# Output products of a first MLP over 384 columns instead of 256, in a Trainium2 kernel of attention and two MLPs

### What does this kernel compute?

```python
# q, k, v: (2, 8, 768, 64); 1536 tokens of width 512
scores = q @ k^T / sqrt(64) + ALiBi-like bias, kept where local (96) or global (8)
x  = softmax(scores) @ v                        # [1536, 512]

h    = x @ w_in                                 # first MLP, w_in [512, 1024]
e    = np.exp(h - h.max(-1))
solu = h * e / (e.sum(-1) + 1e-9)
ln   = (solu - mean) / np.sqrt(var + 1e-6) * g_ln
x2   = ln @ w_out                               # w_out [1024, 512]

h2  = x2 @ w1                                   # second MLP, w1 [512, 2048]
out = (max(h2, 0) + alpha * min(h2, 0)) @ w2    # w2 [2048, 512]
```

### What does the change do?

`down` runs over groups of three tiles (384 columns, four groups in place of six) and makes one set of 128 output rows at a time, all its 24 matmuls in one bank, the four sets taking two banks in turn. Each set has an eviction of its own, and set `m` waits for the eviction of set `m-2`. VectorE's and ScalarE's lists are reordered for groups of three: in a group VectorE takes `b_max`, `b_norm`, `b_solu`, `b_norm`, `b_norm` and then the rest, ScalarE puts the evictions between `b_ln` calls. `solu` has four buffers in place of two, `eb` two in other places. The up products run up to four tiles ahead of the transposes. Because `lnl` now lies where the third quarter of `w1` goes, that quarter is loaded and split late, with the last one, and the second MLP projects four blocks behind in place of three.

```diff
@@ -55,8 +55,13 @@
     PR = 6
     GT = 256
+    WIDE = 3
+    WT = WIDE * P
     TOK = B * S
     GROUPS = TOK // GT
+    BTILES = TOK // P
+    WIDES = TOK // WT
     KD = DM // P
     K1 = F1 // P
     K2 = F2 // P
...
@@ -67,7 +72,7 @@
     CPER = CT // GT
     CTILES = CT // P
     BLOCKS = CGROUPS * K2
-    LAG_D = 3
+    LAG_D = 4
     GRING = 4
     QUARTERS = 4
     QF = F2 // QUARTERS
...
@@ -174,11 +179,13 @@
                                   for n, name in enumerate(("dist", "keep", "fill")))
         g_key_i = at("g_key_i", XH + 12 * S, [P, S], i32)
-        lnh = at("lnh", WK, [P, K1, GT], f32r)
-        lnl = at("lnl", WK + 8192, [P, K1, GT], f32r)
-        eb = at("eb", M2 + 24576, [P, 2, F1])
-        solu = at("solu", M2 + 57344, [P, 2, F1])
+        lnh = at("lnh", WK, [P, K1, WT], f32r)
+        lnl = at("lnl", M2 + 16384, [P, K1, WT], f32r)
+        eb = [at("eb0", M2 + 28672, [P, F1]), at("eb1", WK + 12288, [P, F1])]
+        solu_at = at("solu", M2 + 49152, [P, 4, F1])
+        solu = [solu_at[:, (n + 2) % 4, :] for n in range(4)]
         gh, gl = ([at(f"g{part}{n}", WK + off + 2048 * k, [P, CT], f32r)
                    for n, off in enumerate((20480, 24576, 0, 4096))] for k, part in enumerate("hl"))
...
@@ -312,15 +319,16 @@
                              w1[:, QF * n:QF * (n + 1)].rearrange("(k p) n -> p k n", p=P)).then_inc(w1_in[n], 16)
             sp.wait_ge(x_ready, STEPS)
-            for n in range(QUARTERS - 1):
+            for n in range(QUARTERS // 2):
                 load_w1(n)
-            sp.wait_ge(h_done, 2 * GROUPS)
+            sp.wait_ge(h_done, BTILES)
             for n in range(PARTS):
                 load_weights(w2_raw, w2, w2_in, n)
-            sp.wait_ge(tr_done, 4 * GROUPS)
-            load_w1(QUARTERS - 1)
+            sp.wait_ge(tr_done, 2 * BTILES)
+            for n in range(QUARTERS // 2, QUARTERS):
+                load_w1(n)
             for g in range(CGROUPS):
                 for t in range(CTILES):
                     sp.wait_ge(ostg_ready, CTILES * g + t + 1)
...
-            for m in range(2):
-                split_x(1, m)
+            for g in range(1, GROUPS // B):
+                for m in range(2):
+                    split_x(g, m)
             for n in range(K1):
                 split_out(n)
-            for g in range(GROUPS // B - 1, GROUPS):
-                if g == GROUPS // B:
-                    pool.wait_ge(x_ready, STEPS)
-                if g >= 2:
-                    for m in range(2):
-                        split_x(g, m)
-            for n in range(QUARTERS - 1):
-                split_w1(n)
-            for g in range(GROUPS - 1):
-                pool.wait_ge(x2_evac, 2 * (g + 1))
+            pool.wait_ge(x_ready, STEPS)
+            for g in range(GROUPS // B, GROUPS):
                 for m in range(2):
                     split_x(g, m)
+            for n in range(QUARTERS // 2):
+                split_w1(n)
+            def split_x2(g):
+                pool.wait_ge(x2_evac, KD * -(-GT * (g + 1) // WT))
+                for m in range(2):
+                    split_x(g, m)
+            EARLY = GT * GROUPS - WT
+            for g in range(EARLY // GT):
+                split_x2(g)
             for f in range(K1):
                 if f < K1 - 1:
                     pool.wait_ge(wo_free, f + 1)
                 else:
-                    pool.wait_ge(x2_done, 2 * GROUPS)
+                    pool.wait_ge(x2_done, KD * WIDES)
                 split_w2(f)
-            pool.wait_ge(x2_evac, 2 * GROUPS)
-            for m in range(2):
-                split_x(GROUPS - 1, m)
-            pool.wait_ge(x2_done, 2 * GROUPS)
+                if f == 3:
+                    pool.wait_ge(x2_done, KD * WIDES)
+                    split_w1(2)
             for f in range(K1, K2):
                 split_w2(f)
                 if f == K1 + 1:
-                    split_w1(QUARTERS - 1)
+                    split_w1(3)
+            for g in range(EARLY // GT, GROUPS):
+                split_x2(g)
         @block.tensor
         def _(pe):
...
-            def ln_transposes(g, t):
-                pe.wait_ge(ln_ready, 2 * g + t + 1)
+            def ln_transposes(n):
+                pe.wait_ge(ln_ready, n + 1)
                 for c in range(2):
-                    wait(pe, lnl_ready, 2 * (2 * g + t) + c - 1)
-                    for n in range(4):
-                        last = nc.tensor.transpose(trps[c][:, P * n:P * (n + 1)],
-                                                   solu[:, t, P * (4 * c + n):P * (4 * c + n + 1)], ident[:, :])
+                    wait(pe, lnl_ready, 2 * n + c - 1)
+                    for i in range(4):
+                        last = nc.tensor.transpose(trps[c][:, P * i:P * (i + 1)],
+                                                   solu[n % 4][:, P * (4 * c + i):P * (4 * c + i + 1)], ident[:, :])
                     last.then_inc(tr_done, 1)
             def down(g):
-                pe.wait_ge(lnl_ready, 4 * g + 4)
-                for n in range(2):
+                for m in range(KD):
+                    wait(pe, x2_evac, KD * g + m - 1)
                     for kk in range(K1):
-                        if g == 0 and n == 0:
+                        if m == 0 and kk % 4 == 0:
+                            pe.wait_ge(lnl_ready, 2 * WIDE * (g + 1) - 1 + kk // 4)
+                        if m == 0 and g == 0:
                             pe.wait_ge(wo_ready, kk + 1)
-                        for m in (n, n + 2):
-                            if n == 0 and kk == 0:
-                                wait(pe, x2_evac, 2 * g + m // 2 - 1)
-                            for w, y in ((woh, lnh), (woh, lnl), (wol, lnh)):
-                                last = nc.tensor.matmul(x2ps[m // 2][:, GT * n:GT * (n + 1)],
-                                                        w[:, kk, P * m:P * (m + 1)], y[:, kk, :],
-                                                        start=(kk == 0 and w is woh and y is lnh),
-                                                        stop=(kk == K1 - 1 and w is wol))
-                            if n and kk == K1 - 1:
-                                last.then_inc(x2_done, 1)
-                        if n and g == GROUPS - 1 and kk < K1 - 1:
+                        for w, y in ((woh, lnh), (woh, lnl), (wol, lnh)):
+                            last = nc.tensor.matmul(x2ps[m % 2][:, 0:WT], w[:, kk, P * m:P * (m + 1)], y[:, kk, :],
+                                                    start=(kk == 0 and w is woh and y is lnh),
+                                                    stop=(kk == K1 - 1 and w is wol))
+                        if m == KD - 1 and g == WIDES - 1 and kk < K1 - 1:
                             last.then_inc(wo_free, 1)
+                    last.then_inc(x2_done, 1)
             pe.wait_ge(ident_ready, 1)
             def keep_busy(n):
...
+            up(2)
             pe.wait_ge(p0_evac, STEPS)
             pe.wait_ge(p1_evac, STEPS)
-            ln_transposes(0, 0)
-            up(1, 0)
-            up(1, 1, parts=range(0, 2))
-            ln_transposes(0, 1)
-            up(1, 1, parts=range(2, 4))
+            ln_transposes(0)
+            up(3)
+            ln_transposes(1)
+            up(4)
+            up(5)
+            ln_transposes(2)
+            up(6)
             pe.wait_ge(x_ready, STEPS)
             down(0)
-            for g in range(1, GROUPS - 1):
-                for t in range(2):
-                    ln_transposes(g, t)
-                    up(g + 1, t)
-                down(g)
+            for n in range(WIDE, BTILES - WIDE):
+                ln_transposes(n)
+                if n + 4 < BTILES:
+                    up(n + 4)
+                if n % WIDE == WIDE - 1 and n // WIDE < WIDES - 2:
+                    down(n // WIDE)
             def hidden(n):
...
-            ln_transposes(GROUPS - 1, 0)
-            pe.wait_ge(solu_done, 2 * GROUPS - 1)
+            pe.wait_ge(solu_done, BTILES - 1)
             hidden(0)
-            ln_transposes(GROUPS - 1, 1)
+            down(WIDES - 2)
+            ln_transposes(BTILES - 3)
             hidden(1)
-            down(GROUPS - 1)
-            pe.wait_ge(solu_done, 2 * GROUPS)
+            ln_transposes(BTILES - 2)
+            pe.wait_ge(solu_done, BTILES)
             hidden(2)
+            ln_transposes(BTILES - 1)
+            hidden(3)
+            down(WIDES - 1)
             for n in range(LAG_D, BLOCKS + LAG_D):
                 if n < BLOCKS:
                     hidden(n)
...
-            def b_x2(g):
-                for m in range(2):
-                    act.wait_ge(x2_done, 2 * g + m + 1)
-                    nc.scalar.activation(xT[:, 2 * m:2 * m + 2, GT * g:GT * (g + 1)],
-                                         x2ps[m].rearrange("p (k n) -> p k n", k=2), ACT.Copy).then_inc(x2_evac, 1)
+            def b_x2(g, m):
+                act.wait_ge(x2_done, KD * g + m + 1)
```

(246 more changed lines are left out.)

### Where does the old version spend its time?

One profiled execution on the slowest core, in us unless ns is written; L12 is line 12 of the kernel. 1 busy time (PEld: TensorE's weight loads), 2 busy tenths in 40 slices (PEclk: granted clock), 3 DMA queues, 4 the chain that ended last, 5 costly groups with the idle time before them and its releaser, 6 DMA issues.

```text
span 491.6 us, 8561 instructions
## 1 busy us (share of the span) xinstructions
PE 483.9 (98%) x3320; PEld 412.7 (84%) x3320; DVE 259.6 (53%) x690; ACT 142.8 (29%) x363; POOL 181.8 (37%) x256
## 2 busy tenths in 40 slices
PE   8999999999999999999999999999999999999997
PEld 7778877889999999989888888888888888888885
DVE  7989976676757575761543443344334333433340
ACT  4878873424323232331111111121111112111112
POOL 4689996999991303034999100000000000000000
PEclk9999999999999999999999999999999999999999
DMA  6887651330000000461000000020000002000002
GB/s 193 258 226 223 174 186 45 141 117 2 1 0 1 1 1 1 147 227 55 0 1 0 2 0 0 1 85 1 0 1 0 0 2 86 1 0 2 0 0 87
DMA packets 17212, 27.92 MB, mean 57 GB/s; under 512 B 1489, under 2 KB 8209, under 8 KB 17169
## 3 DMA queue, kind: packets, MB, share of 16 engines
q1 hardware_dynamic: 16352, 26.95, 17.2%
q10 hardware_dynamic: 816, 0.39, 0.3%
HBM read 24.20 MB, written 3.15 MB: 56 GB/s over the span
## 4 chain that ended last, share of the span: by engine, by line
PE 85%; DVE 5%; POOL 5%; ACT 3%; issue 2%; DVEq 0%; ACTq 0%; POOLq 0%
PE bank L680 27%; PE bank L662 26%; PE bank L560 12%; PE bank L587 12%; POOL pr L414 3%; PE bank L519 2%; ACT pr L709 2%; PE bank L502 2%; PE bank L572 2%; PE bank L485 1%; PE bank L600 1%; POOL wil L375 1%; DVE sb L1005 1%; DVE den L1013 1%; DVE stats L1073 1%
## 5 line engine op out<-in xcount | busy, mean ns | idle before, releaser
L1153 DVE TENSOR_SCALAR gw<-bank,acol 128x512 f32<-128x512 f32 x48 | 36.0, 750 | 158.5 <-PE bank L662 158.5
L861 ACT ACTIVATE gh<-gw 128x512 fp32r<-128x512 f32 x48 | 30.4, 633 | 216.3 <-DVE gw L1155 216.3
L662 PE MATMUL bank<-xh,w1h 128*128 128x512 f32 x192 | 74.9, 390 | 0.0
L662 PE MATMUL bank<-xh,w1l 128*128 128x512 f32 x192 | 74.7, 389 | 0.0
L662 PE MATMUL bank<-xl,w1h 128*128 128x512 f32 x192 | 74.7, 389 | 0.0
L680 PE MATMUL bank<-w2h,gh 128*128 128x512 f32 x192 | 74.7, 389 | 0.0
L680 PE MATMUL bank<-w2l,gh 128*128 128x512 f32 x192 | 74.7, 389 | 0.0
L680 PE MATMUL bank<-w2h,gl 128*128 128x512 f32 x192 | 74.7, 389 | 0.0
L587 PE MATMUL bank<-lnh,woh 128*128 128x256 f32 x192 | 54.4, 283 | 0.2 <-issue 0.2
L587 PE MATMUL bank<-lnh,wol 128*128 128x256 f32 x192 | 54.3, 283 | 0.0
L587 PE MATMUL bank<-lnl,woh 128*128 128x256 f32 x192 | 54.3, 283 | 0.0
(11 more groups left out here) (99 smaller groups left out, 816.3 us busy)
## 6 DMA issues: line engine op xcount, KB each, us to landing
w_raw<-in_moe_w_in SPq DMA_DIRECT2D x4, 1024.0 KB, 7.6
w_raw<-in_moe_w_out SPq DMA_DIRECT2D x4, 1024.0 KB, 9.5
vw<-in_v SPq DMA_DIRECT2D x8, 384.0 KB
out<-ostg SPq DMA_DIRECT2D x12, 256.0 KB, 2.1
qT<-in_q SPq DMA_DIRECT2D x7, 384.0 KB, 4.1
kT<-in_k SPq DMA_DIRECT2D x7, 384.0 KB, 5.0
wi_raw<-in_moe_w_in SPq DMA_DIRECT2D x4, 512.0 KB, 4.5
wo_raw<-in_moe_w_out SPq DMA_DIRECT2D x4, 512.0 KB, 4.6
```

The lines of the kernel that those rows point to most:

```text
L662: last = nc.tensor.matmul(gps[n % 4], w[:, q, kk, P * c:P * (c + 1)], x, start=(kk == 0 and w is w1h and x is hi), stop=(kk == KD - 1 and ...
L861: nc.scalar.activation(gh[n % GRING][:, :], gw[:, n % 2, :], ACT.Copy).then_inc(gh_ready, 1)
L1153: nc.vector.tensor_scalar(dst, src, 0.0, acol[:, f:f + 1], ALU.min, ALU.mult).then_inc(gneg_done, 1)
```

### How long did it take before?

| | before |
|---|---|
| median of 3 runs | 493.89 us (493.41 to 493.9) |
| time of the profiled execution | 493.41 us |
| span of the profiled execution | 491.6 us |
| TensorE busy | 483.9 us (98%), 3320 matmuls |
| VectorE busy | 259.6 us (53%) |
| ScalarE busy | 142.8 us (29%) |
| GpSimd busy | 181.8 us (37%) |
| TensorE clock granted | full speed in all 40 slices of the span |

### What was predicted before the run?

TensorE, busy 98% of the span, was taken as the bound. Two waits, 5.6 us, less 2.5 us from wider matmuls made 3.1 us more: 496.9 us, range 494.4 to 499.2.

### What happened to the run time?

Slower: a run takes 1.1% more time than it did.

The changed kernel takes 499.25 us (497.99 to 499.57, 4 runs) against 493.88 us before: a ratio of 1.0106, 95% interval 1.009 to 1.0121, so 5.4 us slower. The profiled execution took 499.09 us, with a span of 497.3 us (491.6 before).

A forecast was written before the change was run, and what follows sets the result against it.

The forecast's parts named there:

- The cause: Output products of the first MLP: wider matmuls save 2.5 us, but waits for set 1's eviction add 5.6 us; slower, chance 0.78.
- The wait: First two groups of `down`: TensorE reaches set 3 after 12.5 us and waits 2.8 us, twice, 5.6 us.
- a chain of 15.3 us: First two groups: max, norm, ln, exponential, solu, norm, ln and eviction on VectorE and ScalarE take 15.3 us before set 3.
- VectorE takes `b_max` before the norm that starts the chain: VectorE's list: the norm comes only after `b_max`, 1.22 us, of the tile whose `up` ends just as `down` starts.
- the third and fourth groups would not wait: Last two groups of `down`: no wait, as the norm starts during a `hidden` block, or evictions precede any norm.
- the second MLP's weights come in time: Second MLP: its first weights and splits were thought to come early enough; no time was added.
- The gain: First MLP's output matmuls: 576 x 0.120 = 69.1 us become 384 x 0.173 = 66.6 us, 2.5 us less.
- The clock: Set 3 after each wait: the forecast had no term for a lower clock, only the waits of 5.6 us.
- The sum: Whole kernel: 5.6 us of waits less 2.5 us gained, 3.1 us more, 496.9 us.

### Why was the prediction right in direction and cause, and short in size?

**The cause.** The prediction said that the wider output products run faster, and that TensorE loses more than that, twice, waiting for one eviction on ScalarE. That is what happened. In the first two of the four groups, the fourth set of 128 output rows needs the bank of the second set. ScalarE's list has the second set's eviction behind `b_ln` of a tile that VectorE has not yet normalised. With that one eviction moved ahead of `b_ln`, and nothing else changed, the kernel took 490.64 us in place of 499.25. The change, done in this order, would have been 3.2 us faster than the kernel before.

**The wait: right.** Predicted were a chain of 15.3 us from the end of the last `up` to the eviction, against 12.5 us of TensorE's work on the first three sets, and so two waits of 2.8 us. In the trace the chain ran from 122.02 to 137.09 us, 15.1 us; TensorE had 12.5 us of work; the two waits were 2.6 us each, 5.2 us in all. The durations came from rows of the kernel before, and the order from reading the three engines' lists side by side. The reading that VectorE takes `b_max` before the norm that starts the chain was confirmed too: with the norm put ahead, the kernel took 490.52 us, although ScalarE's order stayed as it was. ScalarE and VectorE here served their lists strictly in order: ScalarE sat idle for 5.4 us before that `b_ln`, with the bank of the second set full for all but the first 0.3 us of it, and VectorE for 1.8 us before that `b_max`, with the norm next in its list. The Trainium skill states this as a rule ("PSUM — Partial Sum Buffer", section "Engine vs sequencer instructions": the queues of these engines are strict FIFO), and the trace agrees, with the eviction at 136.6 us of a set that TensorE had ended by 130.4. That the third and fourth groups would not wait, and that the second MLP's weights come in time, was right as well: TensorE shows no such wait.

**The gain: right, a little small.** The line through 0.120 us a matmul for 256 columns and 0.227 us for 512 gave 0.173 us for 384; an undisturbed group of 96 matmuls took 16.67 us, 0.1736 us each. Predicted were 2.5 us less. With the waits gone the kernel gained 3.2 us; 0.5 us of the rest is a wait of a transpose for `b_lnl` that the kernel before had and that this order no longer shows.

**The clock: missing.** The step that failed is the price of the wait, "waits 2.8 us, twice: 5.6 us". It counted only the standstill. Behind each one the granted clock fell to the lower level of 1.2 GHz (0.54 and 0.60 of full speed in the two stretches after the first), and ten or so of the set's 24 matmuls started 0.32 us apart where 0.17 is usual: the first ten after the first wait, and ten from the fifth on after the second. That made the fourth set 6.00 and 6.03 us long in place of 4.17, 3.7 us more. When TensorE was given transposes to do during the wait, so that the fourth set started at the same time, the clock stayed full, the set took 4.39 and 4.41 us, and the kernel 496.38 us. So the standstill, and not the wider products, brought the clock down, and of the 3.7 us about 3 are the clock's: 3.2 by the lengths of the sets and the spans of the two traces (497.3 and 494.1 us), 2.9 by the medians. The Trainium skill describes such a pattern for waits on transfers ("TensorE: Matmul & The Clock Gate", section "HAM oscillation — how this bites in real kernels"): a wait lets the clock fall, and the work after it starts slow. Here the wait was on another engine; that the clock falls behind a wait and the next work starts slow, the trace shows too, with the 0.54 and 0.32 us above.

**The sum.** By the medians, the wider products without a wait gain 3.2 us (493.88 to 490.64), the two waits at full clock cost 5.7 us (490.64 to 496.38), and the low clock costs 2.9 us (496.38 to 499.25): 5.4 us slower. Predicted were 2.5 us gained, 5.6 us of waits and nothing for the clock: 3.1 us slower, given as 496.9 us (the terms make 497.0). So the waits by themselves were priced rightly, and the time missed by only 2.4 us, less than the clock cost, because the gain had been put 0.7 us too low; that part is luck. The measured 499.25 us lies just outside the upper end of the predicted range, 499.2. One execution of the changed kernel took 497.99 us, with a mean granted clock of 0.997 where the others had 0.993. Worked out from these means, about 3 us of it ran at the lower level, and about 7 us of the others (an estimate), as if only one of its two standstills had brought the clock down; no trace of that execution was kept, so this is not shown. Whether a shorter wait in place of this one would also have cost clock was not tried.

### What carries over to other kernels?

When a group grows or an eviction is split into parts, write down for every buffer that TensorE takes again what stands ahead of its eviction in the evicting engine's list, and add up that chain from its true start, here a max that waits for the last product; an eviction that is due early must not stand behind work that another engine delivers late. Price a wait of TensorE as the standstill plus the slow matmuls that may follow: here each 2.6 us of waiting made its group 4.4 to 4.5 us longer. Where the wait can't be removed, harmless work for TensorE during it can keep the clock, as 24 transposes did here; but taking the wait away, by moving one eviction ahead, was worth three times as much (8.6 us against 2.9).

### What did the runs show of the hardware?

In the profiled execution of the changed kernel a standstill of 2.6 us was followed by ten or so matmuls of 384 columns at the lower clock, 1.2 GHz, both times. With 24 transposes done in that time, the granted clock stayed full. After the first the low clock was there at once (0.32 us from start to start), after the second four matmuls still ran 0.17 to 0.18 us apart before it fell. In the kernel before, TensorE's longest wait behind its start (the first 1.5 us) was 0.9 us, and the granted clock stayed full in every slice. From start to start, a matmul in a stream with changing weights at full clock took 0.120, 0.174 and 0.227 us for 256, 384 and 512 columns. The three lie on a line: 0.013 us, and 0.107 us for each 256 columns.
